# Products of 96 columns in place of 48 in the outputs and state updates of a chunked linear attention

**Profiler page.** How to read it: one execution, slowest core, us unless ns; L and a number is a source line. 1 busy time by engine, 2 the same in 40 slices (tenths; PEclk the granted TensorE clock), 3 DMA queues, 4 the chain that set the end, 5 groups by cost and what they waited for, 6 DMA issues and landing times.

```text
span 1039.8 us, 15436 instructions
## 1 busy us (share of the span) xinstructions
PE 979.0 (94%) x6154; PEld 950.7 (91%) x6154; DVE 496.7 (48%) x798; ACT 360.8 (35%) x541; POOL 16.4 (2%) x12
## 2 busy tenths in 40 slices
PE   0389999999999999999999999999999999999997
PEld 0278899899899899999999999999999999999997
DVE  5888878989926744224234222542233214223220
ACT  7787756877411521121121121341212103121120
POOL 0000000000000000000000000040000000000000
PEclk9889989999989999999999999999999999999999
DMA  6799975995692083011011020010010001000000
GB/s 210 202 236 297 289 212 163 249 260 163 173 323 80 35 295 104 31 61 45 30 61 45 30 69 16 16 54 24 1 45 32 15 15 53 23 0 23 9 16 26
DMA packets 96744, 104.74 MB, mean 101 GB/s; under 512 B 13105, under 2 KB 90289, under 8 KB 96689
## 3 DMA queue, kind: packets, MB, share of 16 engines
q1 hardware_dynamic: 96688, 104.00, 34.5%
HBM read 70.86 MB, written 33.11 MB: 100 GB/s over the span
## 4 chain that ended last, share of the span: by engine, by line
PE 90%; ACT 4%; DVE 3%; issue 1%; DMA 0%; SPq 0%; DVEq 0%; ACTq 0%
PE bank L233 21%; PE bank L234 21%; PE bank L235 21%; PE score_banks L1167 5%; PE bank L1185 3%; PE bank L1183 3%; PE bank L1252 3%; PE bank L1196 3%; PE bank L1244 2%; PE bank L1228 2%; PE bank L1246 2%; PE score_banks L243 1%; PE bank L1159 1%; PE bank L1242 1%; ACT w_area L764 1%
## 5 line engine op out<-in xcount | busy, mean ns | idle before, releaser
L121 ACT ACTIVATE hh<-bank 128x384 fp32r<-128x384 f32 x192 | 94.5, 492 | 375.0 <-PE bank L235 375.0
L209 DVE SCALAR_TENSOR_TENSOR hl<-bank,hh 128x384 fp32r<-128x384 f32 x192 | 107.0, 557 | 194.2 <-ACT hh L121 194.2
L233 PE MATMUL bank<-w2h,hh 128*128 128x384 f32 x576 | 193.2, 335 | 0.0
L233 PE MATMUL bank<-nTh,w1h 128*128 128x384 f32 x576 | 193.0, 335 | 0.0
L235 PE MATMUL bank<-w2h,hl 128*128 128x384 f32 x576 | 192.5, 334 | 0.0
L235 PE MATMUL bank<-nTh,w1l 128*128 128x384 f32 x576 | 192.5, 334 | 0.0
L234 PE MATMUL bank<-nTl,w1h 128*128 128x384 f32 x576 | 192.4, 334 | 0.0
L234 PE MATMUL bank<-w2l,hh 128*128 128x384 f32 x576 | 192.4, 334 | 0.0
L233 PEld LDWEIGHTS bank<-nTh,w1h 128*128 128x128 f32 x576 | 108.1, 188 | 0.4 <-issue 0.3
L234 PEld LDWEIGHTS bank<-w2l,hh 128*128 128x128 f32 x576 | 108.2, 188 | 0.0
L233 PEld LDWEIGHTS bank<-w2h,hh 128*128 128x128 f32 x576 | 108.1, 188 | 0.0
(11 more groups left out here) (159 smaller groups left out, 1278.2 us busy)
## 6 DMA issues: line engine op xcount, KB each, us to landing
w_area<-k_turn SPq DMA_DIRECT2D x24, 384.0 KB, 5.6
w_area<-q_turn SPq DMA_DIRECT2D x24, 384.0 KB, 6.5
q_turn<-w_raw SPq DMA_DIRECT2D x30, 192.0 KB, 3.1
k_turn<-n_area SPq DMA_DIRECT2D x24, 192.0 KB, 2.5
k_turn<-w_flat SPq DMA_DIRECT2D x24, 192.0 KB, 3.3
u_scratch<-h_area SPq DMA_DIRECT2D x24, 192.0 KB, 3.7
w_raw<-in_moe_w_ch SPq DMA_DIRECT2D x2, 2304.0 KB, 13.4
x_flat<-u_scratch SPq DMA_DIRECT2D x4, 1152.0 KB, 10.9
```

The source lines that it names most:

```text
L121: self.nc.scalar.activation(self.hh[:, m, :], self.mm_bank[(g * (KF + TPG) + m) % 2][:, 0:TG], ACT.Relu).then_inc(self.h_high, 1)
L209: self.nc.vector.scalar_tensor_tensor(out=self.hl[:, m, :], in0=self.mm_bank[(g * (KF + TPG) + m) % 2][:, 0:TG], scalar=0.0, in1=self.hh[: ...
L233: self.nc.tensor.matmul(out, lh, rh, start=(n == 0), stop=False)
```

**Starting point.**

| what | value |
|---|---|
| time, median of 3 runs | 1038.14 us (1037.69 to 1039.16) |
| profiled execution, its own time | 1041.78 us |
| profiled execution, span | 1039.8 us |
| PE busy (matmul) | 979.0 us, 94% of the span |
| PEld busy (weight loads) | 950.7 us, 91% |
| DVE busy | 496.7 us, 48% |
| ACT busy | 360.8 us, 35% |
| PE's share of the chain that ended last | 90% |
| granted TensorE clock, mean | 0.98 |

**Task.**

```python
def _attn_ref(q, k, v, a_re, a_im):
    B, H, S, D = q.shape
    ...
    for t in range(S):
        ar, ai = (a_re_n[:, :, t, :, None], a_im_n[:, :, t, :, None])
        new_re = ar * S_re - ai * S_im
        new_im = ar * S_im + ai * S_re
        kv = np.einsum('bhd,bhe->bhde', k[:, :, t], v[:, :, t])
        S_re, S_im = (new_re + kv, new_im)
        y[:, :, t] = np.einsum('bhd,bhde->bhe', q[:, :, t], S_re)
    return y.astype(np.float32)

def reference(**kwargs):
    ...
    attn_out = _attn_ref(**attn_kwargs)
    x = np.ascontiguousarray(attn_out.transpose(0, 2, 1, 3)).reshape(B, S, H * D)
    x = _moe_ref(x=x, **moe_kwargs)
    return _moe2_ref(x=x, **moe2_kwargs)
```

**Change tried.** The matmul that multiplies the queries with the state, and the one of the update, now take the columns of their own head and of the next (96 in place of 48; the last head keeps its 48). The second half of the result lies where the next head's own product starts anew, and is overwritten by it. In an output the state part now comes first and starts the accumulation, and the score part, with its own 48 columns, comes second. In a batch's first chunk there is no state part, and the score part takes the 96 columns.

```diff
--- before.py
+++ after.py
@@ -1176,13 +1176,17 @@
                 if m:
                     pe.wait_ge(y_ready, m)
 
+            def with_next(h):
+                return slice(h * D, min(h + 2, H) * D)
+
             def output(m, h):
                 p, n = part_of[m], update_no(m) - 1
                 cols = slice(h * D, (h + 1) * D)
                 later = m % NCH > 0
-                made = mm(y_bank[:, cols], pr[:, h, :], v_sb[:, p.s, m - p.first, cols], start=True, stop=not later)
                 if later:
-                    made = mm(y_bank[:, cols], qT[:, m % RING, h, :], state[:, n % 3, cols], start=False, stop=True)
+                    mm(y_bank[:, with_next(h)], qT[:, m % RING, h, :], state[:, n % 3, with_next(h)], start=True, stop=False)
+                own = cols if later else with_next(h)
+                made = mm(y_bank[:, own], pr[:, h, :], v_sb[:, p.s, m - p.first, own], start=not later, stop=True)
                 if h == H - 1:
                     made.then_inc(y_made, 1)
 
@@ -1192,8 +1196,8 @@
                 if n:
                     pe.wait_ge(st_free, n)
                 for h in range(H):
-                    cols = slice(h * D, (h + 1) * D)
-                    summed = mm(st_bank[0:HD2, cols], kt[:, h, :], v_sb[:, p.s, m - p.first, cols], start=True, stop=True)
+                    summed = mm(st_bank[0:HD2, with_next(h)], kt[:, h, :], v_sb[:, p.s, m - p.first, with_next(h)],
+                                start=True, stop=True)
                 summed.then_inc(st_made, 1)
 
             def turn_y(m):
```

**After the run.** The kernel needs nearly the same time, 0.46% less.

The changed kernel took 1033.2 us (median of 18 runs, 1032.02 to 1034.35). The kernel before, run beside it, took 1038.96 us (median of 18 runs; one took 5367.1 us, the others 1032.34 to 1047.33). The ratio, without the run of 5367.1 us, is 0.9954 (95% interval 0.9936 to 0.9972; the two medians alone give 0.9945), so the change made the kernel about 0.5% faster. The direction is as forecast and the median lies in the range, but 1029.4 us had been named: a gain of 8.7 us was forecast, and 5 to 6 us were measured (4.9 us from the 1038.14 us that the forecast started from, 5.8 us from the runs beside it).

A forecast was written before the change was run, and what follows sets the result against it. TensorE, nearly always busy, was taken to bound the recurrent stage up to about 320 us. 1038.1 - 10.4 (lost clock) + 0.7 (cost) = 1028.4 us; with about 1 us for data waits, 1029.4 us, range 1027 to 1038.6.

The forecast's parts named there:

- the cost: In the recurrent stage, doubling columns adds 0 to 5 ns to each of 280 update instructions, 0 to 1.4 us; state parts nothing.
- that the falls go: Both clock drops, at 140 to 160 us and 300 to 320 us, disappear; called likeliest, giving 1029.4 us.
- The term for the lost clock: Two windows with mean clock 0.74 each lose 5.2 us of full-speed work, 10.4 us together, taken off the time.
- The 0.7 us added for the cost: Amount added to the time in the sum, beside a stated 0 to 1.4 us for doubled columns in the updates.
- waits for data: At 300 to 320 us transfers are dense (315 GB/s), so part of the gain may become waiting; about 1 us allowed.
- The other case that was named: Only one of the two clock drops in the recurrent stage disappears, giving about 1033.6 us.

**Why the prediction was right in direction and wrong in size.**

**Main cause: the wider state parts of the outputs keep TensorE at 2.4 GHz.** The work got no cheaper. Before, TensorE fell to half clock (1.2 GHz) for about 10 us at a time in the attention, twice in the profiled execution and, by the times and mean clocks of the plain runs, from not at all to about three times in an execution. After the change no run shows the time or mean clock of such a fall: all 18 lie at 1032.0 to 1034.4 us with a clock of 0.988 to 0.990, where the kernel before ran from 1033.2 to 1046.6 us at 0.989 down to 0.975. With the outputs alone widened the kernel took 1033.17 us (ratio 0.9944, 0.9921 to 0.9966); with the updates alone 1037.2 us (0.9987, no difference in the time that can be told, though six of its twelve runs, against 3 of 29 of the kernel before, took under 1036 us, so the updates may have a share); with the order of the two parts alone changed 1038.32 us (1.0003). With the state parts of the kernel before cut to 24 columns it took 1070.88 us (1046.68 us at the least), though it did less, at an unchanged pace of 0.67 us for a head at full clock. The size of those products moves the time in both directions through the clock. With the outputs, the score parts of the four first chunks were widened too, and what these add was not tested apart. Why one execution has a fall and another of the same kernel has none stays open.

The Trainium skill, "TensorE: Matmul & The Clock Gate", section "What's actually happening", says that the clock has two states, 1.2 and 2.4 GHz, and that "activity releases the throttle". The traces agree on the states, with a granted clock of 0.50 within a fall (148 to 152 us before) and 1.00 between falls; and fewer columns at the same pace gave lower mean clocks: 0.938 to 0.974 with 24, 0.975 to 0.989 with 48, 0.988 to 0.990 with 96. The same page's section "Why this matters for your kernels" lays drops in the middle of a kernel to idle gaps of the engine. Here the clock stayed at 0.50 over 4 us in which matmuls and weight loads were both busy for all 4.00 us, and the wait just ahead of each fall in the attention was 0.30 us at most. The measurement decides for these falls; the short one of the changed kernel, told below, did follow waits.

**Right: the cost.** 0 to 1.4 us had been put down for doubling the columns, as the weight load sets the pace. None of it was seen. The sixteen instructions of an update took 1.32 us with 48 and with 96 columns, and a head with its scores took 0.67 us with 24, 48 and 96 columns in the state part. The page just named, section "LDWEIGHTS (loading the stationary operand)", says that a weight load lasts by its columns, at P / 1.2 ns, whatever the contraction size; as an estimate that is 107 ns for 128 columns and 80 ns for 96. The traces agree at full clock: the six instructions of a head, with 128-column weights, take 112 ns each (0.67 us in all), and those of an update, with 96-column weights, 82.5 ns each.

**Right: that the falls go.** It was said that both falls of the profile would go, as they came in the stretch of 48-column products. The clock at 140 to 160 us and at 300 to 320 us rose from 0.74 to 1.00. One profile doesn't show it, as the profile with only the updates widened had 1.00 there too; the times and clocks of the 18 runs do.

**Wrong: the size of the gain, as the sum started from the wrong execution.** The term for the lost clock was 10.4 us: the two falls, 5.1 to 5.2 us each, read from the profiled execution and taken off the median of the plain runs, 1038.1 us. But the profiled execution had taken 1041.78 us, and its two falls are in that time. The median run had about one, by its time and its mean clock of 0.983 against 0.98 in the profiled one: of 29 runs of the kernel before, 16 lie at 1037.0 to 1039.2 us, and 8 at 1041.8 to 1042.6 us, where the profiled one is. 1041.78 - 10.2 is 1031.6 us, near the fastest runs of the changed kernel (1032.02 us); 1038.14 - 10.2 is a time that no execution of any variant reached (the lowest was 1031.84 us). So the term of 10.4 us should have been about 5 us for the median: 1038.1 - 5.1 = 1033.0 us, and 1033.2 us was measured. The 0.7 us added for the cost and the 1 us added for waits for data did not come either. That the median still lay in the range of 1027 to 1038.6 us owes more to its width than to the sum. The other case that was named, 1033.6 us if only one fall goes, comes close by luck: all falls of this kind went, and the median run had about one to lose. The table of before had both numbers, 3.6 us apart, and that gap was the sign.

**Missed: a short fall elsewhere.** In the profiled execution of the changed kernel the clock was at 0.50 for about 3.4 us around 336 us, which costs 1.7 us; the profile of before has none there. Windows of it, and PE's timeline:

```profile
334.00:336.00 2.00, 0.63 (x2) 0.63 (x3) 2.00 (x5) 2.00 (x3) 0.00 (x0) 0.77 0.00 0
336.00:338.00 2.00, 2.00 (x8) 2.00 (x7) 2.00 (x3) 0.27 (x1) 0.00 (x0) 0.50 0.00 0
338.00:340.00 2.00, 2.00 (x14) 1.98 (x14) 1.63 (x1) 0.85 (x3) 0.00 (x0) 0.88 0.00 0
```

```profile
332.64 1.14 PE L1217 MATMUL bank<-res_area,w_area 128*1 128x193 f32 x6 [0.46 <-ACT w_area L764]
335.37 3.75 PE L1232 MATMUL bank<-res_area,w_area 128*128 128x193 f32 x12 [1.59 <-DVE w_area L998]
```

It follows waits of 0.46 us for ScalarE and 1.59 us for VectorE, ahead of the last batch's Fourier products, which the change does not touch. The kernel before has the same waits there (0.46 and 1.58 us), and its clock was 1.00 from 340 to 352 us:

```profile
344.60 2.23 PE L1228 MATMUL bank<-res_area,w_area 128*128 128x193 f32 x12 [1.58 <-DVE w_area L998]
```

So the waits alone don't make this fall, and what does was not tested. The profiled execution with only the outputs widened had no such fall (clock 1.00 from 320 to 340 us). Some of the changed kernel's plain runs may hold it: 5 of the 18 have a clock of 0.990 and took 1032.0 to 1032.9 us, and 13 have 0.988 or 0.989 and took 1032.5 to 1034.4 us. With these 1.7 us the account closes to about 1 us: 1041.78 - 10.2 + 1.7 = 1033.3 us, against 1034.1 us in the profiled run. Of the 0.8 us left over, 0.57 us lies ahead of 90 us, where the update that began at 89.34 us begins at 89.91 us. The first update already begins 0.57 us later (55.48 against 54.91 us). TensorE then makes up most of that, and loses it again in one wait of 0.57 us for ScalarE that ends at 71.55 us and that the kernel before did not have.

**Not there: waits for data.** About 1 us was allowed for transfers that come too late when TensorE is faster. Waits of PE in the attention, after:

```profile
PE bank L1159 <- ACT w_area L764: 3.9, 15, 0.3
...
PE bank L1208 <- ACT h_area L757: 0.6, 1, 0.6
...
PE score_banks L1167 <- DMA w_area<-q_turn: 0.4, 1, 0.4
```

The waits for data are 0.4 us for queries, against 0.3 us for queries and 0.5 us for keys before. Those of the key transposes for ScalarE are 3.9 us in both, and the 0.6 us for ScalarE is the wait at 71 us named above.

**What to carry to other kernels.**

Where the weight load sets the pace of short matmuls, more moving columns are free (here 96 moving columns against weights of 96 and 128 columns), and they can keep TensorE's clock up; look at the granted clock in small windows, as the busy shares of PE and PEld don't show a fall. Before taking a loss that one profile shows off the median, compare the profiled execution's own time with the plain runs: if it is longer, it holds more of that loss than the median does. Where the times of one kernel come in groups, judge a change by a dozen runs and their mean clocks; a single profile of the variant with only the updates widened showed no fall at all, and its median was 1037.2 us.

**What the runs showed of the hardware that was not expected.**

- Cutting one of three matmuls of a head from 48 to 24 columns, at the same pace and with the same waits, made the kernel 3% slower by the medians (1070.88 against 1038.57 us) through the clock.
- The clock fell to half and stayed there while matmuls and weight loads were busy for 4.00 of 4.00 us (144 to 156 us in the profile of before).
- The same waits of 0.46 us and 1.59 us had a short fall behind them in one trace and none in another (clock 1.00).
- The kernel before is not steady at one time, but takes about 1033 to 1035, 1038, 1042 or 1046 us, as its mean clock is 0.984 to 0.989, 0.983, 0.979 or 0.976.
